# Two attention rounds ahead of a feed-forward stream: reordering the first loads and moving the low parts to VectorE

### What does this kernel compute?

```python
for t in range(S):
    kt, vt, rt, wt = (k[:, :, t], v[:, :, t], r[:, :, t], w[:, :, t])
    cur = np.einsum('bhd,bhe->bhde', u[None] * kt, vt)
    y[:, :, t] = np.einsum('bhd,bhde->bhe', rt, state + cur)
    state = wt[:, :, :, None] * state + np.einsum('bhd,bhe->bhde', kt, vt)
# y as x of 3072 x 384
h = (x @ w1) * (x @ w2) @ w3 @ w_out        # 384 -> 1024 -> 1024 -> 384
g = h2 * clip(h2 + 3, 0, 6) / 6 @ w_out2    # h2 = h @ w_in, 384 -> 2048 -> 384
```

### Which lines change?

The first r and k (`load_x(0)`) move from ScalarE's queue into SyncE's, behind w, the first block of w3 and the first quarter of w_out; the first w is loaded and squared in two halves; the other first loads are reordered. TensorE starts with 6 products of zeros instead of 9. In rounds 0 and 1 the state and the block products no longer wait for the outputs, the square of the next w and the second set of diagonals come earlier on ScalarE, and the folds are spread otherwise. GpSimd's first product of the bonus term moves to slot 2 in rounds 0 and 1. The low parts `abl` are all made by VectorE.

```diff
-FOLD_EARLY = 13
-FOLD_BEHIND = ((2, 2, 2, 2, 1, 2, 2, 3, 2), (3, 2, 2, 2, 1, 2, 2, 3, 3))
+FOLD_EARLY = 14
+FOLD_BEHIND = ((2, 2, 2, 2, 1, 2, 2, 2, 2), (4, 3, 2, 2, 1, 2, 2, 2, 2))
...
+    w_halves = [slice(0, NQ // 2), slice(NQ // 2, NQ)]
...
-            e.dma_start(W[:], wT[n]).then_inc(w_in_, 16)
+            for half, cols in zip(w_first, w_halves):
+                e.dma_start(W[:, cols], wT[n, :, cols]).then_inc(half, 16)
...
     def square(act, n):
-        act.wait_ge(w_in_, 16 + 32 * n)
         if n == 0:
             act.wait_ge(setup_pool, 2)
-        nc.scalar.activation(SQ[:], W[:], ACT.Square).then_inc(act_sq, 1)
+        for i, cols in enumerate(w_halves if n == 0 else [slice(0, NQ)]):
+            act.wait_ge(*((w_in_, 32 * n) if n else (w_first[i], 16)))
+            nc.scalar.activation(SQ[:, cols], W[:, cols], ACT.Square).then_inc(act_sq, 1)
...
             if n == 0:
                 act_first_coef(act)
+            if n < NG:
+                square(act, n + 1)
         elif slot == 1:
             copies(act, n, 2)
             diagonals(act, n, 0)
-        elif slot == 2:
+            if n < NG:
+                diagonals(act, n, 1)
+        elif slot == 2 and n >= NG:
             diagonals(act, n, 1)
...
         def new_state():
-            e.wait_ge(pe_Y, n + 1)
+            if n >= NG:
+                e.wait_ge(pe_Y, n + 1)
...
         elif slot == 5 and n < NG:
             left_of_first_state()
+            new_state()
+            block_products()
...
-            if n < KEPT:
+            if NG <= n < KEPT:
                 new_state()
-            if ahead and n <= NG:
+            if n == NG:
                 block_products()
...
-        def bonus_terms(m):
+        def bonus_r_u(m):
             e.wait_ge(rk_in, 16 * m)
...
+        elif slot == 2:
+            e.wait_ge(pe_L, 2 * n + 2)
+            bonus_r_u(n + 1)
         elif slot == 5 and n + 1 < ROUNDS:
             e.wait_ge(dve_t4, n + 2)
+            if n >= NG:
+                bonus_r_u(n + 1)
             bonus_terms(n + 1)
...
-    def pool_ab_lo(e, m, f):
+    def dve_ab_lo(e, m, f):
+
         e.wait_ge(act_hi, KF * m + f + 1)
         at = (KF * m + f) % BUFS
-        nc.gpsimd.tensor_tensor(abl[:, at, :], ab[:], abh[:, at, :].bitcast(FP32), ALU.subtract).then_inc(pool_lo, 1)
...
         load_w(sync, 0)
         w3_load(sync, 0)
-        for q in range(4):
+        wo_load(sync, 0)
+        load_x(sync, 0)
+        for q in range(1, 4):
             wo_load(sync, q)
         w3_load(sync, 1)
+        sync.dma_start(ub[:].rearrange("p o c -> p (o c)"), u.partition_broadcast(P)).then_inc(u_in, 16)
+        load_rk(sync, 1)
+        w3_load(sync, 2)
         load_v(sync, 0)
-        w3_load(sync, 2)
-        sync.dma_start(ub[:].rearrange("p o c -> p (o c)"), u.partition_broadcast(P)).then_inc(u_in, 16)
...
-        load_rk(sync, 1)
...
-        for i in range(9):
+        for i in range(6):
             nc.tensor.matmul(pa[:, 0:DM], zeros[:, 0:P], zeros[:], start=True, stop=True)
...
-        act.wait_ge(w_in_, 16)
-        load_x(act, 0)
         square(act, 0)
...
-                for it in folded(*was):
+                first = slot != 1 or n >= NG
+                for it in folded(*was) if first else []:
                     act_fold(act, it)
                 act_round(act, n, c, n % NG, slot, c % 2)
+                for it in folded(*was) if not first else []:
+                    act_fold(act, it)
...
                 dve_round(dve, ln, n, n % NG, slot, n // NG % 2)
+                for m, f in ends(*slot_before(n, slot), "b") if n >= NG else []:
+                    dve_ab_lo(dve, m, f)
...
-                for m, f in ends(*slot_before(n, slot), "b") if n >= NG else []:
-                    pool_ab_lo(pool, m, f)
                 pool_round(pool, lp, n, n % NG, slot)
```

More of the change, by code:

```diff
@@ L215, in sem @@
         return nc.alloc_semaphore(name)
+    w_first = [sem("w_first0"), sem("w_first1")]
     x_in = [sem("x_in0"), sem("x_in1")]
@@ L250, in program @@
     pool_link = sem("pool_link")
-    pool_ruk, pool_lo, pool_dec = (
-        sem("pool_" + x) for x in ("ruk", "lo", "dec"))
+    pool_ruk, pool_dec = (sem("pool_" + x) for x in ("ruk", "dec"))
     HEAD = ((0, D), (HALF, HALF + D))
@@ L457, in diagonals @@
     def diagonals(act, n, o):
-        if n == 0:
-            act.wait_ge(setup_pool, 1)
         if n:
@@ L589, in off_zero @@
         def off_zero(m):
[L590 to L593, removed]
+            parts = w_halves if m == 0 else [slice(0, NQ)]
+            for i, cols in enumerate(parts):
+                e.wait_ge(act_sq, i + 1 if m == 0 else m + 2)
+                ln.inc(nc.vector.tensor_scalar(SQ[:, cols], SQ[:, cols], TINY * TINY, 2 * TINY, ALU.is_lt, ALU.mult))
+            for i, cols in enumerate(parts):
+                ln.wait(len(parts) - 1)
+                ln.inc(nc.vector.tensor_tensor(W[:, cols], W[:, cols], SQ[:, cols], ALU.add))
         def pair_products(m):
@@ L700, in bonus_terms @@
             lp.inc(nc.gpsimd.tensor_tensor(ruk, ruk, ub[:].unsqueeze(2).to_broadcast([P, 2, GB, PAIRS * D]), ALU.mult))
+        def bonus_terms(m):
             lp.wait()
+            ruk = nrk[:, 0]
             ruk = ruk.rearrange("t o b c -> t (o b c)")
@@ L740, in pe_ff1 @@
                 if i == 0:
-                    pe.wait_ge(*((dve_lo, f + 1) if m == LAST else (pool_lo, KF * m + f + 1)))
+                    pe.wait_ge(dve_lo, KF * m + f + 1)
                     pe.wait_ge(act_hi, KF * m + f + 1)
@@ L772, in dve_ab_mult @@
             e.wait_ge(act_hi, KF * m + f)
-            e.wait_ge(*((dve_lo, f) if m == LAST and f else (pool_lo, KF * m + f)))
+            e.wait_ge(dve_lo, KF * m + f)
         nc.vector.tensor_tensor(ab[:], pb[:, :], a_sb[:], ALU.mult).then_inc(dve_ab, 1)
@@ L780, in act_ab_hi @@
         nc.scalar.activation(abh[:, (KF * m + f) % BUFS, :], ab[:], ACT.Copy).then_inc(act_hi, 1)
-    def pool_ab_lo(e, m, f):
+    def dve_ab_lo(e, m, f):
         e.wait_ge(act_hi, KF * m + f + 1)
         at = (KF * m + f) % BUFS
-        nc.gpsimd.tensor_tensor(abl[:, at, :], ab[:], abh[:, at, :].bitcast(FP32), ALU.subtract).then_inc(pool_lo, 1)
-    def dve_ab_lo(e, f):
-        e.wait_ge(act_hi, KF * LAST + f + 1)
-        at = (KF * LAST + f) % BUFS
         nc.vector.tensor_tensor(abl[:, at, :], ab[:], abh[:, at, :].bitcast(FP32), ALU.subtract).then_inc(dve_lo, 1)
@@ L1130, in wo_lo @@
                                     ALU.subtract).then_inc(dve_wo, 1)
+        for m, f in ends(ROUNDS - 1, SLOTS - 1, "b"):
+            dve_ab_lo(dve, m, f)
         for f in range(KF):
             dve_ab_mult(dve, LAST, f)
-            dve_ab_lo(dve, f)
+            dve_ab_lo(dve, LAST, f)
             for q in wi_parts(f):
@@ L1220, in _ @@
             for slot in range(SLOTS):
-                for m, f in ends(*slot_before(n, slot), "b") if n >= NG else []:
-                    pool_ab_lo(pool, m, f)
                 pool_round(pool, lp, n, n % NG, slot)
-        for m, f in ends(ROUNDS - 1, SLOTS - 1, "b"):
-            pool_ab_lo(pool, m, f)
     stack.close()
```

### What does the profiler show before the change?

One profiled execution on the slowest core, in us unless ns is written; L12 is line 12 of the kernel. 1 busy time (PEld: TensorE's weight loads), 2 busy tenths in 40 slices (PEclk: granted clock), 3 DMA queues, 4 the chain that ended last, 5 costly groups with the idle time before them and its releaser, 6 DMA issues.

```text
span 852.2 us, 19091 instructions
## 1 busy us (share of the span) xinstructions
PE 839.2 (98%) x8235; PEld 670.2 (79%) x8235; DVE 498.5 (58%) x633; ACT 343.5 (40%) x678; POOL 111.5 (13%) x86
## 2 busy tenths in 40 slices
PE   9989999999999999999999999999999999999998
PEld 5556778778778777788888888888888888888886
DVE  7868879789798888881354533433433433433332
ACT  2546454453552452552344433333323333333222
POOL 1110323423413323321000000000000000000000
PEclk9989999999999999999999999999999999999999
DMA  9934315045034043103002001001001001000001
GB/s 330 344 80 118 73 49 120 27 94 118 25 98 97 26 118 83 39 27 148 39 1 111 1 1 38 1 0 38 1 1 37 1 1 37 0 0 37 0 0 38
DMA packets 12270, 51.02 MB, mean 60 GB/s; under 512 B 1856, under 2 KB 1984, under 8 KB 10464
## 3 DMA queue, kind: packets, MB, share of 16 engines
q1 hardware_dynamic: 11904, 48.83, 19.7%
q10 hardware_dynamic: 288, 1.05, 0.3%
HBM read 45.16 MB, written 4.72 MB: 59 GB/s over the span
## 4 chain that ended last, share of the span: by engine, by line
PE 83%; DVE 12%; issue 2%; DMA 1%; ACT 1%; DVEq 0%; ACTq 0%
PE bank L948 23%; PE bank L734 19%; PE bank L970 11%; PE bank L747 9%; PE HB L970 8%; DVE X L538 5%; PE PT L970 4%; PE HB L310 2%; PE HB L331 2%; PE bank L821 1%; DVE T L542 1%; DVE XR L622 1%; DMA X<-in_rkT 1%; PE HB L320 1%; PE HB L365 1%
## 5 line engine op out<-in xcount | busy, mean ns | idle before, releaser
L1151 DVE SCALAR_TENSOR_TENSOR graw<-gt,bank 128x512 f32<-128x512 f32 x95 | 65.3, 688 | 169.3 <-ACT gt L1058 169.3
L1058 ACT ACTIVATE gt<-bank 128x512 f32<-128x512 f32 x95 | 56.8, 598 | 179.3 <-PE bank L948 179.3
L734 PE MATMUL bank<-xh,w12h 128*128 128x512 f32 x288 | 114.8, 399 | 0.3 <-DVE ab L774 0.3
L734 PE MATMUL bank<-xh,w12l 128*128 128x512 f32 x288 | 114.3, 397 | 0.0
L734 PE MATMUL bank<-xl,w12h 128*128 128x512 f32 x288 | 113.8, 395 | 0.0
L948 PE MATMUL bank<-zh,wih 128*128 128x512 f32 x288 | 112.0, 389 | 0.0
L948 PE MATMUL bank<-zl,wih 128*128 128x512 f32 x288 | 112.0, 389 | 0.0
L948 PE MATMUL bank<-zh,wil 128*128 128x512 f32 x288 | 112.0, 389 | 0.0
L1153 DVE TENSOR_TENSOR gl<-graw,gh 128x512 fp32r<-128x512 f32 x95 | 65.8, 692 | 66.4 <-ACT gh L1062 66.4
L1062 ACT ACTIVATE gh<-graw 128x512 fp32r<-128x512 f32 x95 | 60.0, 632 | 72.0 <-DVE graw L1151 72.0
L538 DVE TENSOR_TENSOR X<-X,T 128x1024 f32<-128x1024 f32 x60 | 83.6, 1394 | 2.9 <-ACT XR L432 0.5
(11 more groups left out here) (139 smaller groups left out, 1476.5 us busy)
## 6 DMA issues: line engine op xcount, KB each, us to landing
nrk<-in_rk SPq DMA_DIRECT2D x11, 768.0 KB, 7.5
X<-in_rkT SPq DMA_DIRECT2D x20, 384.0 KB, 7.2
nv<-in_vp SPq DMA_DIRECT2D x12, 512.0 KB, 4.1
out_y<-osb SPq DMA_DIRECT2D x18, 256.0 KB, 2.1
W<-in_wT SPq DMA_DIRECT2D x22, 192.0 KB, 3.5
w<-in_w3T SPq DMA_DIRECT2D x8, 512.0 KB, 9.4
w12raw<-in_w SPq DMA_DIRECT2D x3, 1024.0 KB, 14.8
wiraw<-in_w_in SPq DMA_DIRECT2D x1, 3072.0 KB, 11.0
```

What stands on the lines that cost most here:

```text
L734: last = nc.tensor.matmul((pa if kind == "a" else pb)[:, :], lhs, (xh, xl, xh)[part][par][:, kk, :], start=(i == 0), stop=(i == UP // 2 - 1))
L1058: nc.scalar.activation(gt[:], hb[f % 2][:, :], ACT.Relu, bias=3.0).then_inc(act_t, 1)
L1151: nc.vector.scalar_tensor_tensor(graw[:], gt[:], 6.0, hb[f % 2][:, :], ALU.min, ALU.mult).then_inc(dve_g, 1)
```

### How fast was the old version?

| | before |
|---|---|
| time, median of 3 | 852.67 us |
| profiled execution: time, span | 853.95 us, 852.2 us |
| PE busy | 839.2 us (98%) |
| DVE busy | 498.5 us (58%) |
| ACT busy | 343.5 us (40%) |
| POOL busy | 111.5 us (13%) |
| mean granted TensorE clock | 0.995 |
| chain that ended last, by engine | PE 83%, DVE 12%, issue 2%, DMA 1%, ACT 1% |

### What did the forecast say?

TensorE was taken to bound almost the whole span, with gains only in the first 60 us, where it waits for VectorE's chain. 1.0 + 1.4 + 2.0 - 1.0 is 3.4 us, giving 849.3 us, range 845.5 to 853.5.

### What happened to the run time?

Change in run time: +1.3%.

The changed kernel takes 864.18 us (median, 863.35 to 865.01) where the kernel before took 852.76 in the same comparison: ratio 1.0134, 95% interval 1.0117 to 1.0152. It is slower by 1.3%, about 11.4 us. The profiled execution took 865.01 us with a span of 862.4, 10.2 us more than the 852.2 of before.

The account below looks back on a forecast made before the run.

Parts of the forecast that it names:

- the account of the first 60 us: First 60 us: TensorE waits there for VectorE's chain, so time can come only from there; terms 1.0, 1.4 and 2.0 us.
- The hole in round 1: Round 1, TensorE busy 2.26 of 6 us: two more folds and an earlier chain fill part of it; no separate size.
- The start: Start, VectorE waiting for the first r and k: they land about 3 us earlier, w's halves save 0.5; counted 1.0 us.
- an earlier fold: Start of TensorE: three fewer products of zeros let the fold begin sooner, but w3's second block lands later; counted nothing.
- The state update no longer waiting for the outputs: Rounds 0 and 1: without the wait for TensorE's outputs the chain gains 1.4 us in each, the second hidden by TensorE's work.
- Avoiding the slow stretch: Round 1, 50 to 56 us at the 1.2 GHz level: avoiding it is worth up to 2.6 us, counted 2.0.
- The charge of 1 us for the subtractions: Middle: VectorE takes over 40 subtractions, 28 us, load 83% to about 91%, X updates should shorten; 1 us charged as loss.
- The strongest way to the other side: Each of ten rounds: VectorE delivers products of a and b 0.7 us late, giving 856 us; slower overall given 0.20.

### Why was the prediction wrong?

The forecast was 849.3 us, 845.5 to 853.5; measured were 864.18. The change makes the kernel slower by 1.3%, and the cause is the order of ScalarE's work in rounds 0 and 1, together with the spread of the folds; the two were not separated. The kernel before with nothing but that order and spread took 863.18 us (ratio 1.0113). The changed kernel with the squares back in their old place and the fold's copies ahead of the diagonals took 853.04 us (ratio 0.9988); with the squares put back alone it took 857.21 us, with the fold's copies put back alone 855.72 us. The two recoveries overlap, since each shortens the same wait.

How it acts is seen in the changed kernel's trace. With 14 folds ahead in place of 13, the second block of the fold closes in slot 0 of round 0, so that TensorE needs its copy from ScalarE before the second scores. That copy now stands behind ScalarE's square of the next w, which waits for w to land (to 26.36 us), a copy of the scores' operand `XR` and 16 diagonals, 3.9 us. TensorE waits 6.4 us for it, 12.2 us over both rounds. After each hole it runs at a granted clock of 0.50 for 5 us, the 1.2 GHz level; before there was one such hole and one such stretch. In the first 80 us it loses 9.3 us of busy time (72.84 before, 63.54 after). About 0.8 us of the loss lies outside the profiled span (time less span 2.5 us, before 1.7); the kernel with the new order and spread alone does not have it (1.7), and what makes it was not tried.

Point by point:

- **The step that failed is the account of the first 60 us.** The prediction took TensorE's waits there to be waits for VectorE's chain and so followed VectorE alone; that ScalarE's stream was reordered at the same time it neither priced nor named as a rival. That term, put at nothing, measured 12.2 us of waits of TensorE in two places. The hole in round 1, whose filling was counted as part of the gain, grew from 3.7 us of standing to 6.3, and a second one of 6.4 us opened in round 0.
- **The start: 1.0 us for the earlier r and k.** VectorE had the operand of the first scores ready 0.86 us earlier (it starts on it at 15.24 us, before at 16.10), about as predicted, but TensorE was not ready: the folds wait 2.3 us for w_out behind r and k, and the first scores start at 20.26 us, before at 17.50. The prediction saw that a block of w3 would land late, and so counted nothing for an earlier fold; it was w_out that landed late, and it cost the start. How much of that reaches the end is not settled: with the first r and k back in their old queue, and ScalarE's order put back, the kernel took 851.79 us, against 853.04 with the loads as changed, and the intervals overlap.
- **The state update no longer waiting for the outputs: 1.4 us.** It was not tried alone. In the kernel with ScalarE's order and the first r and k put back the wait is gone, but the state starts at 37.12 and 64.2 us, before at 35.70 and 63.40; in round 0 the second scores ahead of it come 3.9 us later than before. The step was sized on a chain that otherwise stays where it was, and it did not. That kernel took 851.79 us, while moving the low parts alone took 852.16 us. So the early state, the halves of w, the 6 products and the bonus together show no gain in time that these runs can measure. Its median span is 2.6 us shorter than that of the kernel before in the same comparison, with the low parts alone 1.7 us shorter, but time less span is 2.5 us in it and 1.7 in the other, which takes the difference back.
- **Avoiding the slow stretch: 2.0 us.** Even with ScalarE's order put back it was still there in the profiled execution, the longest of ten: TensorE stood for 3.6 us in the middle of the second scores of round 1, in the kernel before for 1.96, and the mean granted clock from 50 to 60 us was 0.72, before 0.70. In two of the ten executions, 851.02 and 853.34 us, the mean clock over the span is 1.000, in none of 44 of the kernel before (0.998 at most); they are not clearly faster than the rest. The stop that opens this hole is not a wait for VectorE's chain, as the last section shows.
- **The charge of 1 us for the subtractions had the wrong sign.** Moving them alone made the kernel faster, 852.16 us (ratio 0.9978, 0.9962 to 0.9994). VectorE was to go from 83% to about 91% of the middle; it went to 84% (234.62 of 280 us): 23.9 us of subtractions were added, and the other instructions became about 16 us shorter. The prediction had the mechanism, shorter X updates, but let it count for almost nothing.
- **The strongest way to the other side**, VectorE delivering late in every round and giving 856 us, did not happen: TensorE is busy for 280.00 of the 280 us from 120 to 400 us. The loss came from a place that no rival named.

### What carries over to other kernels?

An instruction moved ahead on an engine that works in order moves everything behind it back, and if it waits for a transfer, it passes that wait on to consumers that never needed the data. When a diff reorders an engine that looks idle (ScalarE was 40% busy here), list for each of its results who waits for it and what now stands in front, before counting the gain on the engine that looks critical. Where blocks of filler work close belongs on the same list, since it decides which copy the next critical step waits for; how much of the loss here is due to it alone was not measured.

### What was not expected of the hardware?

Work on GpSimd made VectorE's instructions longer by about two thirds of the time that the same work costs on VectorE itself: about 16 us against 23.9 from 120 to 400 us. In the kernel before, the updates of r and k (`X`) took 1225 ns in the median and up to 2208 ns in that stretch; with the subtractions on VectorE the longest took 1227 ns. The Trainium skill, page "SBUF — State Buffer", section "SBUF: two separate sides", says that VectorE and GpSimd share a pair of ports under an exclusive lock, which a VectorE instruction with two inputs in SBUF also needs. The trace agrees with that, with 23.9 us of work added for 2.57 us of busy time; that it is the lock was not isolated. Which groups change points the same way (before, then with the subtractions moved): the products of w, with both inputs in SBUF, become shorter, the product `ab`, with one input in PSUM, does not.

```profile
L542 DVE TENSOR_TENSOR T<-W 128x512 f32<-128x512 f32 x8 | 8.4, 1055 | 0.2
L774 DVE TENSOR_TENSOR ab<-bank,a_sb 128x512 f32<-128x512 f32 x34 | 23.2, 683 | 6.6 <-PE bank L734 6.6
...
L541 DVE TENSOR_TENSOR T<-W 128x512 f32<-128x512 f32 x8 | 5.5, 685 | 0.0
L773 DVE TENSOR_TENSOR ab<-bank,a_sb 128x512 f32<-128x512 f32 x35 | 23.9, 684 | 10.3 <-PE bank L733 10.3
```

In single instructions of the kernel before: a product of w that starts at 159.51 us, while GpSimd subtracts from 158.88 to 160.62, takes 1.67 us; a copy of scores out of PSUM from 149.58 us, beside a subtraction from 150.26 to 151.56, takes 1.33 us, which is what it takes in the mean.

The stop of 1.96 us in the middle of the second scores of round 1, for which the trace names no wait, lasted 0.87 us in the profiled execution of the kernel with only the subtractions moved to VectorE (850.65 us, the second shortest of ten) and 3.6 us in the one with ScalarE's squares and fold copies put back (856.65 us, the longest of ten). It comes at the same place of TensorE's program in every kernel that has it: after 601 weight loads and 601 products, whatever they work on. Up to the stop, in the kernel before and with both put back:

```profile
0.00:48.82 48.82, 43.74 (x601) 27.66 (x601) 38.41 (x51) 20.88 (x47) 7.25 (x16) 1.00 0.94 317
0.00:52.05 52.05, 46.07 (x601) 28.24 (x601) 38.85 (x53) 21.42 (x50) 6.95 (x16) 0.97 0.88 294
```

In each of the five kernels with the stop, one 16 KB transfer on the DMA queue that the profile marks "q8 instruction" ends 1.3 to 1.5 us before TensorE goes on (at 49.49 us for 50.78 in the kernel before, at 54.27 for 55.62 with both put back). So the likely cause is that TensorE waits for its own next instructions, which come late while the loads still fill the DMA engines; no run tried it. In the changed kernel the same transfer, 58.04 to 59.78 us, falls into the wait for the fold's copy and shows no stop of its own.
